# Attention and two MLPs in one kernel: q and k of two heads turned whole, ten moves a pair, direct first scores

### Which function is being tuned?

```python
def _attn_ref(q, k, v, tau):                      # (4, 8, 576, 64) float32
    scale = 1.0 / np.sqrt(q.shape[-1])
    scores = scale * np.matmul(q, k.transpose(0, 1, 3, 2))
    thresh = np.max(scores, axis=-1, keepdims=True) - tau
    scores = np.where(scores >= thresh, scores, -1000000000.0)
    scores = scores - np.max(scores, axis=-1, keepdims=True)
    attn = np.exp(scores)
    attn = attn / (np.sum(attn, axis=-1, keepdims=True) + 1e-09)
    return np.matmul(attn, v)

x = _attn_ref(q, k, v, tau).transpose(0, 2, 1, 3).reshape(2304, 512)
h = x @ w1_in                                     # 512 -> 2048
neg, pos = h <= -1, h >= 1
g = np.where(pos, h, np.where(neg, 0.0, (h + 1) ** 2 / 4))
x = g @ w1_out                                    # 2048 -> 512
h = x @ w2_in
out = (h - np.tanh(h)) @ w2_out
```

### What does the change do?

Raw q and k of both heads of a pair now lie side by side, so one transpose of 96 rows by 128 columns turns both heads, and four groups of three transposes turn a pair. The splitting comes after the turn: ScalarE copies the turned group to `turned`, and GpSimd makes `high` and `low` from it, in six operations a pair. Ten DMAs a pair then carry them to one buffer, `stack`, which holds for each head k exchanged, k, q and the padded last q rows; these are issued by the sync engine (three of the first pair's by ScalarE). The first two tiles are scored straight from `high` and `low`, with four matmuls of depth 64 in place of two of depth 128. Loads of q and k go in one DMA a head. Before the first turn TensorE turns the identity matrix 13 times. The rest of the diff moves the waits and the early weight splits accordingly.

```diff
-    QK_LOADS, V_LOADS = 2 * 16, 4 * 16
+    QK_LOADS, V_LOADS = 4 * 16, 4 * 16
+    K_MOVES, KQ_MOVES = 4 * 16, 6 * 16
+    DIRECT_TILES = 2
+    WARM = 13
...
-    qk_view = [a.rearrange("b (j two) (t p) d -> (b j) p two t d", two=2, p=NB) for a in (q, k)]
+    qk_view = [a.rearrange("b (j two) (t p) d -> (b j) p two t d", two=2, p=NB) for a in (k, q)]
...
-            qk_raw = sb(att, "qk_raw", [NB, 2, 2, 2 * NBT, D])
-            qk_halves = sb(att, "qk_halves", [NB, 2, 2 * NBT, 2 * D])
-            q_stack = sb(att, "q_stack", [P, 2, 2, QW], F32R)
-            k_stack = sb(att, "k_stack", [P, 2, 2, 2, S], F32R)
+            qk_raw = sb(att, "qk_raw", [NB, 2, 2, NBT, 2, D])
+            turned = sb(att, "turned", [P, 2, S])
+            high = sb(att, "high", [P, 2, S], F32R)
+            low = sb(att, "low", [P, 2, S], F32R)
+            stack = sb(att, "stack", [P, 2, 2, 3 * S + 2 * REM], F32R)
...
-        def prep_bank(y, prologue):
-            return (ps_rem, ps_o, ps_pt[:, 0, :], ps_pt[:, 1, :])[y % 4] if prologue else ps_rem
+        def turn_bank(p, y):
+            bank = (ps_pt[:, 0, :], ps_pt[:, 1, :], ps_o, ps_rem)[y] if p < 2 else ps_rem
+            return bank[:, PREP_AT:PREP_AT + HALF]
         def prep_part(y):
-            return (1, 1, 0, 0)[y // 2], y // 2 % 2, y % 2
+            return y // 2, slice(y % 2 * HALF, (y % 2 + 1) * HALF)
+        def turn_tiles(p):
+            first = TPP * p
+            if p == 1:
+                return [(0, 0)] * 4
+            return [(first - 16 - p % 2 + 2 * y, 0) for y in range(4)]
+        def split_tiles(p):
+            first = TPP * p
+            if p == 1:
+                return (0, 0, 0, 2, 2, 2)
+            return [first - p % 2 + d for d in (-12, -12, -10, -8, -8, -6)]
+        TURNS = [(at, p, y) for p in range(1, NPAIR) for y, at in enumerate(turn_tiles(p))]
+        SPLITS = [(at, p, part) for p in range(1, NPAIR) for part, at in enumerate(split_tiles(p))]
+        def turns_at(b, t):
+            return [(p, y) for at, p, y in TURNS if at == (TPB * b + t - t % 2, t % 2)]
+        def turns_before(b, t):
+            return sum(1 for at, p, y in TURNS if at < (TPB * b + t - t % 2, t % 2))
+        def move(queue, p, part, head, to_part, cols, at, moved):
+            src = (high, low)[part].rearrange("p x c -> p (x c)")
+            queue.dma_start(
+                stack[D * to_part:D * to_part + D, p % 2, head,
+                      at:at + cols.stop - cols.start].bitcast(F32),
+                src[D * head:D * head + D, cols].bitcast(F32)).then_inc(moved, 16)
+        def move_kq_part(queue, p, part):
+            for head in range(2):
+                move(queue, p, part, head, part, slice(0, 2 * S), S, kq_moved)
+            move(queue, p, part, 1, part, slice(S + 4 * P, 2 * S), 3 * S + REM, kq_moved)
...
-            def load_qk(p, par, wait=True):
-                if isinstance(p, int) and p == 2:
-                    sp.wait_ge(first_lo_done, 4)
-                elif wait:
-                    wait_apart(sp, qk_lo_done, 4 * p - 8, sp_passed)
+            def load_qk(p):
+                par = p % 2
+                if p >= 2:
+                    sp.wait_ge(prep_turned, 4 * (p - 1))
                 for x in range(2):
-                    sp.dma_start(qk_raw[:, par, x].rearrange("p (h t) d -> p h t d", h=2),
-                                 qk_view[x][p]).then_inc(qk_loaded[par], 16)
-            def load_v(p, par, wait=True):
-                if wait:
-                    wait_apart(sp, o_ready, 2 * p - 2, sp_passed)
+                    for head in range(2):
+                        sp.dma_start(qk_raw[:, par, x, :, head, :], qk_view[x][p][:, head]
+                                     ).then_inc(qk_loaded[par], 16)
...
-            def swap_k(p, par):
-                wait_apart(sp, prep_stacked, 8 * p + 4, sp_passed)
-                for src, dst in ((0, D), (D, 0)):
-                    sp.dma_start(k_stack[dst:dst + D, par, :, 1, :].bitcast(F32),
-                                 k_stack[src:src + D, par, :, 0, :].bitcast(F32)).then_inc(
-                                     k_swapped, 16)
-            def pair_step(p, par):
-                known_p = isinstance(p, int)
-                if not known_p or p + 1 < NPAIR:
-                    load_qk(p + 1, 1 - par)
-                swap_k(p, par)
-                load_v(p, par)
+            def halves_ready(p, which, part):
+                if p == 0:
+                    sp.wait_ge((first_hi_done, first_lo_done)[part], (2, 4)[which])
+                else:
+                    sp.wait_ge(split_done, 6 * (p - 1) + (3, 6)[which])
+            def move_k(p):
+                if p >= 2:
+                    sp.wait_ge(scores_ready, TPP * (p - 1))
+                for part in range(2):
+                    halves_ready(p, 0, part)
+                    for head in range(2):
+                        move(sp, p, part, head, 1 - part, slice(0, S), 0, k_moved)
+            def move_kq(p):
+                for part in range(0 if p else 1, 2):
+                    halves_ready(p, 1, part)
+                    move_kq_part(sp, p, part)
...
+            for head in range(2):
+                sp.dma_start(qk_raw[:, 0, 0, :, head, :], qk_view[0][0][:, head]).then_inc(
+                    first_loaded, 16)
             sp.dma_start(tau_col[:], tau.partition_broadcast(P)).then_inc(tau_loaded, 16)
-            for x in (1, 0):
-                for head in range(2):
-                    rows = slice(head * NBT, (head + 1) * NBT)
-                    sp.dma_start(qk_raw[:, 0, x, rows, :], qk_view[x][0][:, head]).then_inc(
-                        (qk_loaded[0], first_loaded)[x], 16)
-            load_qk(1, 1, False)
-            swap_k(0, 0)
-            load_v(0, 0, False)
-            load_chunk(0)
-            load_qk(2, 0)
-            swap_k(1, 1)
-            load_v(1, 1, False)
-            load_chunk(1)
-            pair_step(2, 0)
-            load_chunk(2)
-            pair_step(3, 1)
-            with sp.Fori(2, NPAIR // 2 - 1) as i:
-                for par in range(2):
-                    pair_step(2 * i + par, par)
-            pair_step(NPAIR - 2, 0)
-            load_chunk(3)
-            pair_step(NPAIR - 1, 1)
+            load_qk(1)
+            for p in range(NPAIR):
+                move_k(p)
+                if 0 < p < NPAIR - 2:
+                    load_qk(p + 2)
+                move_kq(p)
+                load_v(p)
+                if p == 0:
+                    load_qk(2)
+                if p in (0, 1, 2, NPAIR - 2):
+                    load_chunk((0, 1, 2, NPAIR - 2).index(p))
...
-            def split_qk(b, p, x):
-                pp, par = PPB * b + p, p % 2
-                which, head = (1, 1, 0, 0)[x], x % 2
-                rows = slice(head * NBT, (head + 1) * NBT)
-                raw = qk_raw[:, par, which, rows, :]
-                hi = qk_halves[:, which, rows, 0:D]
-                pool.wait_ge(qk_loaded[par], QK_LOADS * (PPB // 2 * b + p // 2 + 1))
-                wait_apart(pool, prep_turned, 8 * pp - 8 + 2 * x + 2, pool_passed)
-                nc.gpsimd.tensor_scalar(hi.bitcast(F32R), raw, 1.0, 1.0, ALU.mult,
-                                        ALU.mult).then_inc(qk_hi_done, 1)
-                pool.wait_ge(qk_hi_done, 4 * pp - 4 + x + 1)
-                nc.gpsimd.tensor_tensor(qk_halves[:, which, rows, D:2 * D], raw, hi,
-                                        ALU.subtract).then_inc(qk_lo_done, 1)
+            def split_qk(p, part):
+                which, piece = part // 3, part % 3
+                done = 6 * (p - 1) + part
+                if piece == 0:
+                    pool.wait_ge(prep_copied, 4 * (p - 1) + (2, 4)[which])
+                    pool.wait_ge(k_moved, K_MOVES * p)
+                    pool.wait_ge(kq_moved, KQ_MOVES * p)
+                    if p == 1:
+                        pool.wait_ge(scores_ready, DIRECT_TILES)
+                    nc.gpsimd.tensor_scalar(high[:, which, :], turned[:, which, :], 1.0, 1.0,
+                                            ALU.mult, ALU.mult).then_inc(split_done, 1)
+                    return
+                cols = slice((piece - 1) * HALF, piece * HALF)
+                pool.wait_ge(split_done, done - piece + 1)
+                nc.gpsimd.tensor_tensor(low[:, which, cols], turned[:, which, cols],
+                                        high[:, which, cols], ALU.subtract).then_inc(split_done, 1)
...
-                for t in (t0, t0 + 1):
-                    p, x = divmod(t + SPLIT_AHEAD, TPP)
-                    if x < 4 and pair_lives(b, p, 1):
-                        split_qk(b, p, x)
...
-            def first_high(x):
-                which, head = (1, 1, 0, 0)[x], x % 2
-                rows = slice(head * NBT, (head + 1) * NBT)
-                act.wait_ge(first_loaded if which else qk_loaded[0], QK_LOADS)
```

(221 more changed lines are left out.)

### Where does the old version spend its time?

The page is one execution under the profiler, slowest core; times in us unless marked ns, Lnnn a source line. Parts: engine busy times, 40 slices in busy tenths (PEclk is TensorE's granted clock), DMA queues, the critical chain, the costliest instruction groups (busy, mean ns, idle before and its releaser), DMA issues.

```text
span 1121.7 us, 17096 instructions
## 1 busy us (share of the span) xinstructions
PE 1095.4 (98%) x6128; PEld 927.2 (83%) x6128; DVE 647.5 (58%) x1483; ACT 428.3 (38%) x819; POOL 324.2 (29%) x379
## 2 busy tenths in 40 slices
PE   4999999999999999999999999999999999999998
PEld 4777787778768888888889998988888888899997
DVE  5888888888956554454455578743433433433432
ACT  4888888888834332232233232211111111111111
POOL 4867676767775300000000048440000000000000
PEclk9999999999999999999999999999999999999999
DMA  6443434243234000000000013110010010010101
GB/s 133 98 102 65 97 76 85 65 96 84 52 94 150 1 1 1 1 1 1 1 1 1 1 51 119 57 39 0 1 38 1 1 38 1 1 38 1 29 1 29
DMA packets 92705, 46.18 MB, mean 41 GB/s; under 512 B 58832, under 2 KB 84432, under 8 KB 92624
## 3 DMA queue, kind: packets, MB, share of 16 engines
q1 hardware_dynamic: 92624, 45.10, 16.3%
HBM read 30.93 MB, written 4.72 MB: 32 GB/s over the span
## 4 chain that ended last, share of the span: by engine, by line
PE 90%; DVE 6%; ACT 2%; issue 1%; DMA 1%; SPq 0%; ACTq 0%; DVEq 0%
PE ps_h L938 33%; PE ps_y L964 33%; PE ps_scores L833 8%; PE ps_o L917 8%; PE ps_pt L847 5%; PE ps_rem L804 3%; DVE neg_max L669 1%; DVE act_out L712 1%; DVE g_lo L725 1%; PE ps_rem L852 1%; DVE g_hi L722 1%; ACT mid L562 1%; DVE mid L709 1%; DMA k_stack<-k_stack 0%; ACT q_stack L506 0%
## 5 line engine op out<-in xcount | busy, mean ns | idle before, releaser
L938 PE MATMUL ps_h<-x_halves,w_late 128*128 128x512 f32 (+1 forms) x1440 | 316.0, 368 | 0.0
L938 PEld LDWEIGHTS ps_h<-x_halves,w_late 128*128 128x128 f32 x1440 | 263.7, 188 | 36.2
L565 ACT ACTIVATE act_out<-ps_h 128x512 f32<-128x512 f32 (+1 forms) x80 | 44.5, 556 | 330.8 <-PE ps_h L938 327.6
L964 PE MATMUL ps_y<-g_hi,w_late 128*128 128x512 f32 (+1 forms) x480 | 146.7, 368 | 2.9 <-DVE g_lo L725 2.9
L964 PE MATMUL ps_y<-w_late,g_hi 128*128 128x512 f32 x432 | 142.2, 390 | 0.0
L716 DVE TENSOR_TENSOR act_out<-ps_h,act_out 128x512 f32<-128x512 f32 (+1 forms) x80 | 51.0, 638 | 145.8 <-ACT act_out L565 145.8
L669 DVE TENSOR_REDUCE neg_max<-ps_scores 128x1 f32<-128x576 f32 x144 | 103.3, 753 | 44.2 <-PE ps_scores L833 43.7
L722 DVE CAST g_hi<-act_out 128x512 fp32r<-128x512 f32 (+1 forms) x160 | 74.5, 466 | 90.4 <-PE ps_y L964 87.1
L382 POOL TENSOR_SCALAR prob<-prob,row_inv 128x576 f32<-128x576 f32 x144 | 106.2, 749 | 69.9 <-DVE row_inv L701 66.7
L725 DVE TENSOR_TENSOR g_lo<-act_out,g_hi 128x512 fp32r<-128x512 f32 (+1 forms) x160 | 120.6, 754 | 5.5
L515 ACT ACTIVATE expd<-ps_scores,neg_max 128x576 f32<-128x576 f32 x144 | 102.1, 742 | 45.5 <-DVE neg_max L669 45.5
(11 more groups left out here) (88 smaller groups left out, 1612.8 us busy)
## 6 DMA issues: line engine op xcount, KB each, us to landing
k_stack<-k_stack SPq DMA_DIRECT2D x32, 288.0 KB, 4.0
w_raw<-in_moe_w_in_dram SPq DMA_DIRECT2D x24, 256.0 KB, 2.8
w_raw<-in_moe_w_out_dram SPq DMA_DIRECT2D x24, 256.0 KB, 3.0
out_dram<-xy SPq DMA_DIRECT2D x18, 256.0 KB, 3.0
qk_raw<-in_q_dram SPq DMA_DIRECT2D x15, 288.0 KB, 4.1
qk_raw<-in_k_dram SPq DMA_DIRECT2D x15, 288.0 KB, 4.7
v_keys<-in_v_dram SPq DMA_DIRECT2D x32, 128.0 KB, 2.2
w_raw_late<-in_moe_w_in_dram SPq DMA_DIRECT2D x8, 256.0 KB, 5.3
```

The source lines that it names most:

```text
L938: last = nc.tensor.matmul(ps_h[:, c % 2, 0:width], w_in_block(w, c, kt), x_halves[:, x, kt, 0:width], start=kt == 0 and (w, x) == (0, 0), ...
L964: last = nc.tensor.matmul(o, stays, moves, start=c == 0 and (w, g) == (0, 0), stop=c == NC - 1 and (w, g) == (1, 0))
```

### How fast was the old version?

| what | before |
| --- | --- |
| time, median of 3 runs (lowest, highest) | 1125.1 us (1124.53, 1125.16) |
| the profiled execution: time, span | 1123.62 us, 1121.7 us |
| TensorE matmul busy | 1095.4 us, 98% of the span |
| VectorE busy | 647.5 us, 58% |
| ScalarE busy | 428.3 us, 38% |
| GpSimd busy | 324.2 us, 29% |
| bytes moved by DMA, mean rate | 46.18 MB, 41 GB/s |
| first score matmul starts at | 14.46 us |
| granted TensorE clock, whole span | 1.0 |

### Did it help?

Run time went up by 0.69%.

The change made the kernel slower: 1132.6 us, median of 7 runs (1128.92 to 1135.32), against 1125.06 us (1124.53 to 1125.59). The ratio is 1.0069, 95% interval 1.0055 to 1.0084. The profiled execution has a span of 1132.9 us, 11.2 us more than the one before.

The account below looks back on a forecast made before the run. TensorE was taken to bound attention, busy 99.27 of 100 us. Halved turns (15 to 17 us) and the start (4 to 5) gave 19 to 22 us less, minus a few for late moves and VectorE's waits: 1106 us, range 1098 to 1120.

Parts of the forecast that it names:

- The bound and the saving on TensorE: Steady attention: TensorE bounds; 8 of 16 transpose groups per two pairs go, 0.25 to 0.29 us each, saving 15 to 17 us.
- The moves land just before the scores: Each pair: by the schedule the last moves land just before its scores, despite eighteen DMA issues and 1.2 MB more.
- The way to the other side: Issues and moves overrun each pair, scores wait some 2.5 us: 37 us lost against 20 gained, 1142 us; slower 0.11.
- The start: First scores: direct scoring needs no move, starts near 9 us instead of 14.46; third tile waits; 4 to 5 us saved.
- Nothing for the 13 turns of the identity matrix and the doubled direct matmuls: At the start: idle turns may bring faster matmuls earlier, direct tiles need twice the matmuls; nothing counted for the two.

### Why was the prediction wrong?

The forecast was 1106 us, faster; the change took 1132.6 us, slower by 0.7%. The main cause is a new ring of dependence. The parts `high` and `low` of q and k exist once, and GpSimd may split the next pair only when the last move of this pair has landed. Split (9.5 us), six late issues (4.9 us) and landing (3.7 us) follow one another. This ring took 17.4 to 21.1 us, 19.0 on average, and it comes once a pair, where a pair took 18.6 us before. With a second pair of these buffers, and everything else as in the change, the kernel took 1117.4 us, 15.2 us less (1 us of it by the end of the second pair, whose split then starts at 13.61 us in place of 18.05). The end of a pair stands here and below for the start of its last score step; the time of a pair is read from these.

- **The bound and the saving on TensorE: right, the size a little large.** The forecast said that TensorE bounds attention and that halving the groups of transposes, at 0.25 to 0.29 us each in the chain of waits, takes 1.0 to 1.15 us from each pair, with VectorE rising to 92%. With a second pair of buffers, which takes the ring away, a pair took 17.74 us in place of 18.61, 0.87 us less; doubling the transposes again in that kernel gave back 0.75 us a pair. The price of a group in the chain held: over two pairs the turns fell from 4.7 to 2.7 us. VectorE was busy for 90.6 to 92.3 of 100 us. What was sized too small, as far as the traces show, is its wait: once a pair the scores now wait 0.18 us for its mask, which they did not before.
- **The moves land just before the scores: this step failed.** The forecast said that by the schedule the last moves of a pair land just before its scores. It took the splits to run at the tiles that the code gives them, and counted only issues and bytes. That a split also waits for the landing of the moves of the pair before was in the diff, as two waits at its head, and was not followed round. Before the change the split waited for its load and for TensorE to have turned the earlier halves, so no move stood in its ring, and from 25 us on no split began after a wait. After the change GpSimd waited 67.4 us in 13 waits for these landings, and the scores 17.2 us in 9 (both from 30 to 330 us).
- **The way to the other side: right in the symptom, wrong in the cause.** The forecast's way to a slower kernel was that issues and moves overrun the pair and the scores wait some 2.5 us in each. The scores did wait, but from 110 us on only in every second pair, for 0.9 to 1.8 us. And the eighteen issues still fit: with two buffers they took 12.6 us of 17.7 (one pair's, 180.68 to 193.26 us), and the change with all moves from the third pair on left out took 1115.5 us, only 1.9 us less than with two buffers.
- **The start: 4 to 5 us forecast, 4 us lost by the end of the second pair.** Direct scores did start at 8.85 us, as forecast near 9. But the second step came only 1.2 us earlier, at 17.89 us, since it waits for the moves of the first pair, and the second pair's first scores waited 4.61 us for theirs. The step that failed counted one wait, that of the third tile, and gave no term to the load of the DMA engines. From 8 to 36 us 5.91 MB are moved in place of 4.07, and the DMA engines are full. With two buffers, and with the moves of the second pair issued ahead of the loads of v of the first pair and of q and k of the fourth, the kernel took 1111.4 us, 6.0 us less than with two buffers alone, and the second pair ended 2.1 us earlier than before the change; whether the bytes or the issues of those loads held the moves up stays open. The early rings are the long ones, too: 21.1 and 20.1 us for the next two pairs, so the change is 9.4 us behind at the end of the fourth pair. From there to the end of the sixteenth it loses another 1.9 us (223.69 against 221.81 us): all that the halved turns save is eaten.
- **Nothing for the 13 turns of the identity matrix and the doubled direct matmuls: not shown.** The forecast hoped that the turns may bring the faster pace of TensorE on earlier. It came no earlier: three transposes still took 0.68 us at 24.78 us, and eight score matmuls 1.44 us at 26.99 us, where before the change three took 0.47 us at 23.28 us and eight 1.31 us at 23.54 us. No run took these turns or the direct matmuls out alone.

So the ring cost 15.2 us. Without it the change does not lose 7.5 us but gains 7.7, and with the order at the start mended as well it gains 13.6. The other 5 us up to the forecast are, by an estimate from these runs, 3 us of the turns (0.87 in place of some 1.07 us in fifteen pairs) and 2 us at the start (2.1 us earlier in place of 4 to 5).

### What carries over to other kernels?

When a transfer is put between two engines, follow each buffer round until it is free again, and add up producer, issue, landing and the wait of the next producer; if that sum comes near the time of one turn of the pipeline, the buffer has to be double, however idle the engines in the ring look. Where the DMA engines are full at the start, the order of the transfers counts: those that someone waits for go ahead of those that are needed later, which was worth 6.0 us here. And a saving on the engine that bounds comes through only as far as the next busy engine lets it: with VectorE at 90.6 to 92.3 of 100 us, some 1.0 us taken from TensorE's turns gave 0.87 us.

### What did the runs show of the hardware?

- **A short wait can cost twice.** After the wait of 1.83 us that ended at 190.54 us the granted clock of TensorE fell to 0.52 over the next 2.5 us, near the lower of its two levels (1.2 GHz in place of 2.4), and the next eight matmuls of ps_o took 2.33 us in place of the 1.24 us at 117.24 us. After waits of 1.60 us at 114.87 and 1.67 us at 227.61 it did not fall; after one of 1.68 us at 300.67 it did. Busy us (instructions) by stretch after the change: length, PE, PEld, DVE, ACT, POOL, granted clock, DMA share, GB/s; then the two pieces of the chain:

```profile
181.00:188.70 7.70, 7.55 (x58) 5.64 (x56) 7.01 (x24) 6.35 (x15) 3.89 (x6) 1.00 0.91 210
188.70:190.50 1.80, 0.01 (x1) 0.00 (x0) 0.76 (x1) 0.74 (x1) 0.00 (x0) 1.00 0.05 14
190.50:193.00 2.50, 2.46 (x10) 1.62 (x12) 1.18 (x4) 0.39 (x1) 2.29 (x4) 0.52 0.00 0
...
116.45:119.00 2.55, 2.52 (x20) 1.91 (x21) 1.72 (x6) 0.83 (x2) 2.35 (x4) 1.00 0.00 0
...
229.30:232.00 2.70, 2.70 (x22) 2.06 (x23) 1.91 (x6) 1.02 (x2) 2.54 (x4) 1.00 0.01 3
...
302.40:305.00 2.60, 2.60 (x14) 1.52 (x14) 1.85 (x6) 0.74 (x1) 1.19 (x1) 0.66 0.00 0
```

```profile
117.24 1.24 PE ps_o L979 x8
...
191.78 2.33 PE ps_o L979 x8
```

- **The granted clock of a profile's start can be missing.** From 10 to 20 us its column says 1.00 in the change and 0.50 in the kernel with two buffers, though eight score matmuls took 2.26 us in both (at 17.89 and at 17.25 us), against 1.3 us later on.
- **The price of a move inside SBUF.** In the change 144 KB took 2.5 to 2.7 us from issue to landing (medians), 288 KB 4.3 to 4.6 us, and 16 KB issued behind two of these 4.6 to 4.7 us. Two issues of 144 KB took 1.1 to 1.2 us of the queue, and two of 288 KB with one of 16 KB 2.0 to 2.8 us.
- **The releaser that a profile names need not be the one.** At 172.48 us the profile of the change puts GpSimd's wait before a split, 6.22 us, down to ScalarE's copy. By the code that copy is of a part that the split does not wait for yet; it does wait for the moves of the pair before, which were issued until 167.78 us and, by their median of 4.7 us, landed at about that time.
